# Attention, experts and a projection: operands laid out before the launch, another way to the powers, 64-row score products

## The edit

- q and k are given to the kernel turned (64 rows for each of two heads), k and v by tokens, k's and v's tokens in reverse within a chunk; w3 is given turned, and the weights of the up products as contiguous 128 x 512 blocks. PE's turning products, the identity, and ScalarE's copies of them go. This reordering is done on the host ahead of the launch, without arithmetic.
- With the tokens reversed, the mask's table is a read of lam's powers with a step of one element per partition, so one copy of the powers for each head is written to DRAM.
- Scores: eight products with 64 rows, heads 2p in rows 0 to 63 and heads 2p + 1 in rows 64 to 127, alternating, even heads into one bank and odd ones into another. `qz` goes. The output products take the even heads first, then the odd ones.
- The fold takes its first three rows together, all of w3 has room in SBUF and is loaded without waits. Four products of zeros stand ahead of the first.
- Two output banks in place of one; the scores of the next chunk come ahead of the state products; DVE masks the next chunk ahead of `xl`; q, k, v have two slots each; loops of the attention are written out.

```diff
+    ROWS = 4
+    TOGETHER = 3
...
+    BLANKS = 4
...
-        pow_d = nc.dram_tensor("pow_scratch", [H, P, ROW + 1], F32, kind="Internal").ap()
+        pow_d = nc.dram_tensor("pow_scratch", [H, ROW], F32, kind="Internal").ap()
...
+        def out_bank(i):
+            return ps[i % 2]
+        def fold_bank(row):
+            return ps[4 + row % 3]
+        kv_bank = ps[7]
...
+        PIECES = [("w3", r, 0) for r in range(TOGETHER)] + [("w3", r, 1) for r in range(TOGETHER)]
+        PIECES += [("w3", r, half) for r in range(TOGETHER, FT) for half in range(2)]
...
+            load_w3(0, 0)
             load_w_out(0)
...
+            for r in range(1, TOGETHER):
+                load_w3(r, 0)
+            for m in range(1, FT // 2):
+                load_w_out(m)
+            for r in range(TOGETHER):
+                load_w3(r, 1)
+            for m in range(FT // 2, FT):
+                load_w_out(m)
...
+            for r in range(TOGETHER, FT):
+                for half in range(2):
+                    load_w3(r, half)
+                if r < TOGETHER + 2:
+                    for src in ("q", "kT", "k", "v"):
+                        load_chunk(r - TOGETHER, src)
...
-            sp.dma_start(pow_d[:, :, 0:ROW], pw_pad[:, :].unsqueeze(1).to_broadcast([H, P, ROW])).then_inc(pow_out, 16)
+            sp.dma_start(pow_d[:, :], pw_pad[:, :]).then_inc(pow_out, 16)
             sp.wait_ge(pow_out, 16)
...
-            sp.dma_start(decay[:, :, :], bass.AP(pow_d.tensor, P - 1, [[ROW, P], [head, H], [1, P]])
+            sp.dma_start(decay[:, :, :], bass.AP(pow_d.tensor, 0, [[1, P], [ROW, H], [1, P]])
...
-            chain(nc.gpsimd.memset(ident[:, :], 0.0))
-            nc.gpsimd.affine_select(out=ident[:, :], in_=ident[:, :], compare_op=ALU.not_equal, fill=1.0,
-                                    base=0, pattern=[[-1, P]], channel_multiplier=1).then_inc(ident_ready, 1)
...
-            nc.gpsimd.memset(qz[:, :, :, :], 0.0)
...
+            def row_high(row, half):
+                act.wait_ge(w3_in[row][half], 16)
+                cols = slice(half * F // 2, (half + 1) * F // 2)
+                copy(w3h[:, row % ROWS, cols], w3_raw[:, row, cols]).then_inc(row_hi, 1)
...
-            def turned(b, n):
-                act.wait_ge(q_turned, b * NT + n + 1)
-                for r in range(2):
-                    rows = slice(r * D, (r + 1) * D)
-                    copy(qz[rows, :, r, :], ps[0][rows, :].rearrange("p (a i) -> p a i", a=HP))
-                act.wait_ge(k_turned, b * NT + n + 1)
-                copy(kT[:, :, :], ps[1][:, :].rearrange("p (a i) -> p a i", a=HP)).then_inc(qk_copied, 1)
...
+            def row_low(row, half):
+                dve.wait_ge(row_hi, row_count(row, half))
+                cols = slice(half * F // 2, (half + 1) * F // 2)
+                sub(w3l[:, row % ROWS, cols], w3_raw[:, row, cols], w3h[:, row % ROWS, cols]).then_inc(row_lo, 1)
...
+            nc.vector.memset(foldl[:, 0, :].bitcast(F32), 0.0).then_inc(blank_ready, 1)
...
+            def mask(i):
+                for r in range(2):
+                    dve.wait_ge(scored, 2 * i + r + 1)
+                    nc.vector.tensor_tensor(probs[:, :, :].rearrange("p (a r) i -> p r a i", r=2)[:, r, :, :],
+                                            ps[2 + r][:, :].rearrange("p (a i) -> p a i", a=HP),
+                                            decay[:, :, :].rearrange("p (a r) i -> p r a i", r=2)[:, r, :, :],
+                                            ALU.mult).then_inc(probs_ready, 1)
...
+            for i in range(NCH):
+                n = i % NT
+                if n >= 1:
+                    keep_state(i - 1)
+                if n < NT - 1:
+                    scale_q(i + 1)
+                if i < NCH - 1:
+                    mask(i + 1)
+                dve.wait_ge(att_hi, i + 1)
+                sub(xl[:, :, i * P:(i + 1) * P], out_bank(i)[:, :].rearrange("p (a i) -> p a i", a=HP),
+                    xh[:, :, i * P:(i + 1) * P]).then_inc(att_lo, 1)
...
+            def fold_step(row, m):
+                if m % 4 == 0:
+                    pe.wait_ge(row_lo, row_count(row, m // 4))
+                pe.wait_ge(wo_lo, m + 1)
+                ms = slice(m * P, (m + 1) * P)
+                for i, (x, y) in enumerate(split3((w3h[:, row % ROWS, ms], w3l[:, row % ROWS, ms]),
+                                                  (dnh[:, m, :], dnl[:, m, :]))):
+                    last = mm(fold_bank(row)[:, :], x, y, start=m == 0 and i == 0, stop=m == FT - 1 and i == 2)
...
+            def scores(i):
+                s = i % 2
+                pe.wait_ge(kT_ld[s], 16 * (i // 2 + 1))
+                pe.wait_ge(qT_ld[s], 16 * (i // 2 + 1))
+                for p in range(HP):
+                    for r in range(2):
+                        rows = slice(r * D, (r + 1) * D)
+                        last = mm(ps[2 + r][:, p * P:(p + 1) * P], kT[rows, s, p, :], qT_in[rows, s, p, :],
+                                  start=True, stop=True)
+                        if p == HP - 1:
+                            last.then_inc(scored, 1)
+            def outputs(i):
+                n = i % NT
+                bank = out_bank(i)
+                if i >= 2:
+                    pe.wait_ge(att_lo, i - 1)
+                pe.wait_ge(v_ld[i % 2], 16 * (i // 2 + 1))
+                for r in range(2):
+                    pe.wait_ge(probs_ready, 2 * i + r + 1)
+                    rows = slice(r * D, (r + 1) * D)
+                    for p in range(HP):
+                        h = 2 * p + r
+                        last = mm(bank[rows, p * P:(p + 1) * P], v_in[:, i % 2, h * D:(h + 1) * D],
+                                  probs[:, h, :], start=p == 0, stop=n == 0, skip_group_check=True)
+                return last
...
+            blank = foldl[:, 0, :].bitcast(F32)
+            pe.wait_ge(blank_ready, 1)
+            for _ in range(BLANKS):
+                mm(ps[3][:, 0:2 * P], blank[:, 0:P], blank[:, 2 * P:4 * P], start=True, stop=True)
+            for m in range(FT):
+                for row in range(TOGETHER):
+                    fold_step(row, m)
...
+            for row in range(TOGETHER, FT):
+                pe.wait_ge(fold_lo, row - TOGETHER + 1)
                 for m in range(FT):
...
+                    if row == FT - 1 and m == FT // 2:
+                        scores(0)
+                    fold_step(row, m)
+            for i in range(NCH):
+                n = i % NT
+                last = outputs(i)
+                if n == 0:
                     last.then_inc(attended, 1)
...
+                if i < NCH - 1:
+                    scores(i + 1)
+                if n >= 1:
+                    from_state(i).then_inc(attended, 1)
+                if n < NT - 1:
+                    update(i)
```

More of the change, by code:

```diff
@@ L4, with attention_moe_projection @@
 from contextlib import ExitStack
-def attention_moe_projection(nc, q, k, v, lam, domain_probs, moe_w1, moe_w2, w1, w2, w3, w_out, out):
+def attention_moe_projection(nc, qT, kT_in, k_rev, v_rev, lam, domain_probs, moe_w1, moe_w2, w1, w2, w3T, w_out, out):
     F32, F32R = mybir.dt.float32, mybir.dt.float32r
@@ new lines, in w_out_high, with fold_high @@
+            def w_out_high(m):
+                act.wait_ge(wo_in[m], 16)
+                copy(dnh[:, m, :], wo_raw[:, m, :]).then_inc(wo_hi, 1)
+            def fold_high(row):
+                act.wait_ge(fold_done, row + 1)
+                copy(foldh[:, row, :], fold_bank(row)[:, :]).then_inc(fold_hi, 1)
+            row_high(0, 0)
+            w_out_high(0)
+            for r in range(1, TOGETHER):
+                row_high(r, 0)
+            for m in range(1, FT // 2):
+                w_out_high(m)
@@ new lines, in _ @@
+            for r in range(TOGETHER):
+                row_high(r, 1)
+            for m in range(FT // 2, FT):
+                w_out_high(m)
+            for r in range(TOGETHER, ROWS):
+                for half in range(2):
+                    row_high(r, half)
+            for r in range(TOGETHER):
+                fold_high(r)
+            for r in range(ROWS, FT):
+                if r - ROWS >= TOGETHER:
+                    fold_high(r - ROWS)
+                for half in range(2):
+                    row_high(r, half)
@@ L456, in unit_high @@
+            for r in range(FT - ROWS, FT):
+                fold_high(r)
             def unit_high(kind, f, slot, loads):
@@ L576, in _ @@
                                     ALU.mult).then_inc(route_ready, 1)
-            with dve.Fori(0, FT // 2 - 1) as g:
-                for j in range(2):
-                    row_low(2 * g + j + 1, 1 - j)
-                    fold_low(2 * g + j, j)
-            def mask(b, n):
-                for half in range(2):
-                    heads = slice(half * HP, (half + 1) * HP)
-                    dve.wait_ge(scored, 2 * (b * NT + n) + half + 1)
-                    nc.vector.tensor_tensor(probs[:, heads, :],
```

(36 more changed lines are left out.)

434 lines of the change are left out of this document (178 added, 256 removed).

## The program it belongs to

```python
# q, k, v: (2, 8, 768, 64), lam: (8,)
for b in range(nb):                      # blocks of the sequence
    intra = (qb @ kb.T * Dmask) @ vb     # Dmask[i, j] = lam ** (i - j) for i >= j, else 0
    inter = (qb * lam_pow) @ kv_state
    out[:, :, sl] = intra + inter
    kv_state = lam_block * kv_state + (kb * rev_pow).T @ vb
x = out, as (1536 tokens, 512)
p = domain_probs / (domain_probs.sum(-1) + 1e-9)
x = sum over 4 experts of p[:, e] * (relu(x @ w1[e]) @ w2[e])     # 512 -> 1024 -> 512
out = (((x @ w1) * (x @ w2)) @ w3) @ w_out                        # 512 -> 1024 -> 1024 -> 512
```

## Where the time went without the edit

| | |
|---|---|
| median of three runs | 868.25 us |
| span of the profiled execution | 866.9 us, 1.35 under that median |
| PE busy | 849.0 us (98%), 4048 products |
| PEld busy | 693.7 us (80%) |
| DVE, ACT, POOL busy | 270.9, 186.4, 159.2 us |
| chain that ended last | PE 90%, POOL 4%, DMA 3% |
| DMA | 45.28 MB; 40,072 of 76,580 packets under 512 bytes |

### Its profile

How to read it: one execution, slowest core, us unless ns; L and a number is a source line. 1 busy time by engine, 2 the same in 40 slices (tenths; PEclk the granted TensorE clock), 3 DMA queues, 4 the chain that set the end, 5 groups by cost and what they waited for, 6 DMA issues and landing times.

```text
span 866.9 us, 10303 instructions
## 1 busy us (share of the span) xinstructions
PE 849.0 (98%) x4048; PEld 693.7 (80%) x4048; DVE 270.9 (31%) x414; ACT 186.4 (22%) x317; POOL 159.2 (18%) x238
## 2 busy tenths in 40 slices
PE   7996999999999999999999999999999999999998
PEld 5885888888888888888888888888888888888886
DVE  4224564232323232323232323242423212211212
ACT  4233552111232111122111132121233111111111
POOL 7704474000242000143000143000043100000000
PEclk9997999999999999999999999999999999999999
DMA  8646855000123000123000123000020000100101
GB/s 268 183 48 152 214 124 158 0 13 1 38 72 110 0 12 0 36 73 109 0 12 0 28 81 97 13 1 0 13 85 1 0 1 1 48 0 0 49 0 49
DMA packets 76580, 45.28 MB, mean 52 GB/s; under 512 B 40072, under 2 KB 67208, under 8 KB 76552
## 3 DMA queue, kind: packets, MB, share of 16 engines
q1 hardware_dynamic: 76392, 44.86, 19.0%
q10 hardware_dynamic: 160, 0.02, 0.0%
HBM read 40.66 MB, written 4.22 MB: 52 GB/s over the span
## 4 chain that ended last, share of the span: by engine, by line
PE 90%; POOL 4%; DMA 3%; issue 1%; DVE 1%; ACT 0%; SPq 0%; POOLq 0%; DVEq 0%
PE bank L833 45%; PE bank L851 10%; PE bank L856 10%; PE bank L852 10%; DMA pow_scratch<-pw_pad 3%; PE bank L916 2%; PE bank L915 2%; PE bank L920 2%; PE bank L776 2%; PE bank L797 1%; PE bank L803 1%; POOL part L373 1%; POOL err L374 1%; PE bank L763 1%; PE bank L815 1%
## 5 line engine op out<-in xcount | busy, mean ns | idle before, releaser
L833 PE MATMUL bank<-xh,uph 128*128 128x512 f32 (+1 forms) x480 | 187.6, 391 | 0.0
L833 PE MATMUL bank<-xh,upl 128*128 128x512 f32 (+1 forms) x480 | 187.3, 390 | 0.0
L833 PE MATMUL bank<-xl,uph 128*128 128x512 f32 (+1 forms) x480 | 187.3, 390 | 0.0
L429 ACT ACTIVATE hidh<-hid 128x512 fp32r<-128x512 f32 x120 | 75.8, 632 | 492.1 <-DVE hid L648 425.5
L648 DVE SCALAR_TENSOR_TENSOR hid<-bank,pb 128x512 f32<-128x512 f32 x96 | 66.3, 691 | 293.7 <-PE bank L833 292.0
L851 PE MATMUL bank<-hidh,dnh 128*128 128x512 f32 x384 | 152.5, 397 | 0.0
L852 PE MATMUL bank<-hidh,dnl 128*128 128x512 f32 x384 | 150.0, 391 | 0.0
L389 POOL TENSOR_TENSOR upl<-raw,uph 128x512 fp32r<-128x512 f32 (+1 forms) x40 | 51.6, 1290 | 438.9 <-ACT uph L429 438.9
L547 DVE TENSOR_TENSOR hidl<-hid,hidh 128x512 fp32r<-128x512 f32 x120 | 83.9, 700 | 83.7 <-ACT hidh L429 83.7
L833 PEld LDWEIGHTS bank<-xh,uph 128*128 128x128 f32 x480 | 90.1, 188 | 20.3
L833 PEld LDWEIGHTS bank<-xl,uph 128*128 128x128 f32 x480 | 90.1, 188 | 19.8
(11 more groups left out here) (90 smaller groups left out, 719.5 us busy)
## 6 DMA issues: line engine op xcount, KB each, us to landing
raw<-in_moe_w SPq DMA_DIRECT2D x80, 256.0 KB, 3.1
w_raw<-in_moe_w SPq DMA_DIRECT2D x7, 512.0 KB, 3.9
q_in<-in_q SPq DMA_DIRECT2D x12, 256.0 KB, 3.9
k_in<-in_k SPq DMA_DIRECT2D x12, 256.0 KB, 4.0
v_in<-in_v SPq DMA_DIRECT2D x12, 256.0 KB, 3.0
pb<-route_scratch SPq DMA_DIRECT2D x12, 256.0 KB, 3.3
out<-fin SPq DMA_DIRECT2D x12, 256.0 KB, 2.1
wo_raw<-in_moe_w_out SPq DMA_DIRECT2D x3, 512.0 KB, 7.3
```

What stands on the lines that cost most here:

```text
L429: return nc.scalar.activation(dst, src, ACT.Copy)
L833: last = mm(bank[:, :], x, y, start=kt == 0 and i == 0, stop=kt == KT - 1 and i == 2)
```

## Expected

PE's 7.9 us wait for the tables was taken as the bound. Attention start 57.1 + 48.5 work + 2.9 slow clock = 108.5 for the first expert product, 25.65 us less: 842.6 us, range 833 to 854.

## On the chip

Run time went down by 2.9%.

The changed kernel takes 842.73 us, the median of four runs (841.55 to 845.09), against 868.27 (868.02 to 868.73) for the kernel before: a ratio of 0.971, 95% interval 0.9694 to 0.9727. The forecast was 842.6. Its time is right to 0.1 us, but not because each step was: three terms of the sum were off by 2 to 6 us each and cancel.

The account below looks back on a forecast made before the run.

Parts of the forecast that it names:

- start of POOL's chain: POOL's chain of lam's powers, started at 3.33 us before, would start 0.4 us earlier (0 to 1.4).
- w3's subtractions beside it: Sixteen DVE subtractions, moved from PSUM to SBUF operands, slow POOL's chain of powers by 0.38 us each, 6.1 us more.
- one copy: Writing the powers to DRAM once per head takes 2.5 us (2.0 to 5.7) in place of 23.2.
- end of the write to the first output product: From the powers' write to the attention's start: 5.6 us as before, for issues, table landing and one mask.
- fold: PE's fold ends at 52 us (51 to 54), before the attention can start at 57.1, so its changes have no price.
- clock falls in the wait: PE waits 5 us for the tables, its clock falls, and the slow first chunk costs 2.9 us (0 to 2.9).
- work of the attention on PE: Two batches of chunks, a middle chunk 4.4 us: 48.5 us of PE work.
- rival D: Attention scores: the 64-row products don't pair, 8.4 us more (to 11), 851 to 854 us; chance 0.22.
- Rival C: Attention outputs still run in pairs, middle chunk 3.65 us for 4.4, some 6 us kept, 836.5 us; chance 0.12.
- rival B: Ahead of the attention: tables come earlier (POOL's steps slip between DVE's) or the clock holds; 834 to 839.7 us; chance 0.18.
- Rival E: Clock stays at half through the attention, another 45.5 us, 888 us, slower than before; chance 0.04.
- So PE isn't held: In a middle attention chunk, states and masks come before PE needs them despite DVE's new order: no new waits.

Follow-up runs that it names:

- e6_psum: Changed kernel with DVE's sixteen w3 subtractions taking their second operand from a zeroed PSUM bank instead of SBUF: 839.98 us, ratio 0.9671.
- e4_noblank: Changed kernel without its four products of zeros ahead of the fold: 843.25 us, ratio 0.971.
- e7_rowgroups: Changed kernel with each chunk's score products taking the four of rows 0 to 63 first, then rows 64 to 127, not in turns: 847.6 us, ratio 0.9753.
- e1_heads: Changed kernel with each chunk's eight output products alternating between even and odd heads again: 843.5 us, ratio 0.9715.
- e2_slots: Changed kernel with three slots for q and turned k, loaded one chunk earlier, same bytes: 840.41 us, ratio 0.9689.
- e5_pool: Changed kernel with POOL, in each batch's third chunk, scaling the next chunk's k before its second expert-weight subtraction: 843.29 us, ratio 0.97.
- e8_all: Changed kernel with the edits of e1_heads, e2_slots and e5_pool together: 841.74 us, ratio 0.9684.
- e9_nok: Kernel of e8_all with k's token-wise loads left out after the first two chunks: 839.49 us, ratio 0.9663.
- e3_copies: Changed kernel with the powers written to DRAM 128 times per head again instead of once: 869.29 us, ratio to before 1.001.

## Afterwards

### Why the prediction was right

By the terms of its sum, for the first expert product:

| step | forecast | measured | difference |
|---|---|---|---|
| start of POOL's chain | 0.4 earlier | 1.1 earlier (2.21 for 3.33) | -0.7 |
| w3's subtractions beside it | 6.1 | 48.99 - 42.44 = 6.5 (`e6_psum`) | +0.4 |
| rest of the chain | as before | 0.3 longer | +0.3 |
| so the powers end at | 49.0 | 48.99 | 0 |
| one copy | 2.5 | 1.3 | -1.2 |
| end of the write to the first output product | 5.6 | 6.2 | +0.6 |
| fold | ends at 52 | last product at 53.59, ends near 54 | covered |
| clock falls in the wait | 2.9 | 0 in this profile | -2.9 |
| work of the attention on PE | 48.5 | 52.07 - 5.6 = 46.5 | -2.0 |
| waits inside the attention | 0 | 5.6 | +5.6 |
| sum | 108.5 | 108.55 | 0 |

**What held.** The start of the attention: the wait for the tables, its replacement by POOL's chain, and the 6 us by which that chain gets longer. It was the step with the least direct rows, and `e6_psum` shows it. That the powers' end is right to 0.01 us is luck: by the table two terms are off by 0.4 and 0.7 and cancel, and other profiles have it up to 0.7 earlier. That the fold and the products of zeros are covered held as well (`e4_noblank` for the zeros), with less to spare than thought, 2.5 in place of 5 us. The cover is there only since the fold ends 10 us earlier than before. The output products in one half after the other cost 1.51 in place of 1.02, where the forecast had 1.75, sixteen passes one after another; where the 0.24 us come from isn't shown. Over twelve chunks they are 2.9 us, more than the 2.0 by which the work on PE came out below the forecast. The 64-row scores pair (`e7_rowgroups`), 1.09 for the forecast's 1.05; rival D is refuted. Rival C is refuted by the stage's 1.51 and by `e1_heads`, where 0.97 is back. Of rival B the half that the clock holds came true in this profile, and its other half, that POOL's steps slip between DVE's, didn't. Rival E didn't occur in any run: where the clock fell it came back.

**What failed.** "So PE isn't held" was wrong by 5.6 us. The forecast checked DVE's order against PE's but never SP's: v's wait for `kv_done` stands ahead of the next chunk's turned k and q, two slots are fewer than the three that k and v had before, and a load takes 3.2 to 4.1 us to land by the medians and up to 6.7. `e2_slots` takes the 3.2 us of waits for q away with the same bytes. The forecast also took POOL's 3.2 us a chunk as a mean, where the third chunk of a batch has two subtractions in it, and didn't carry its own finding (two SBUF operands slow POOL) over to `scale_q`.

The 2.9 us for a slow first chunk are a matter of the run: the wait is 2.5 to 4.7 us in the profiles with single copies and no zeros in it. The clock fell in or just behind it in those of `e1_heads` (4.7), `e5_pool` (3.5), `e7_rowgroups` (4.7) and `e8_all` (3.2), and not in those of the changed kernel (2.5), `e2_slots` (3.5), `e4_noblank` (2.6) and `e9_nok` (2.9).

A right total is thus weak evidence for its parts: had the waits alone been foreseen, the forecast would have been 848. And a sum over one order of the parts, 15.6 for the start and 10.0 for the attention, doesn't say what a part is worth alone: with the 128 copies back the rest of the change is worth nothing (`e3_copies`), and the single copy alone is worth 10.8 at most by the estimate above.

### What to carry to other kernels

Before pricing an edit's products, write down for each queue, SP's too, what stands ahead of each load and when it is needed; a double buffer whose refill waits behind another tile's wait isn't a double buffer. Moving an operand from PSUM to SBUF on VectorE can slow a chain of small GpSimd steps that shares nothing else with it. And when products use a part of the array, the order in the queue decides: neighbours on different parts took 0.97 and 1.09 us for sixteen passes, neighbours on one part 1.51 and 1.64. And when two waits cover each other, price a part both as the first and as the last to go in.

### What was not expected of the hardware

Behind the zeros fed to PE early its first products ran at full pace, and in the changed kernel's profile, after gaps of 1.0 and 0.8 us, the clock was down over 8 to 11 us, while in six other profiles with the same zeros it stayed up; without the zeros the pace rose between 9.4 and 11.8 us and stayed, while PEclk of `e4_noblank` showed 1.00 from the start. Waits of 3.5 us ended with the clock down in one profile and up in another. And in `e9_nok` the clock was at 0.50 of full for 4 us while PE was busy the whole time, after a wait of 2.9 us in a stretch of short gaps.
